# First four attention jobs: keys transposed by VectorE and scratch transfers, increments moved into the projection stream

### What is the reference?

```python
# batch 4, 8 heads, 768 positions, head size 48
f = 1.0 / (1.0 + np.exp(-f_logit))
for t in range(S):
    state = f[:, :, t, :, None] * state + np.einsum('bhd,bhe->bhde', k[:, :, t], v[:, :, t])
    y[:, :, t] = np.einsum('bhd,bhde->bhe', q[:, :, t], state)
# x: 3072 tokens of 384 channels
h = x @ w_in            # 384 x 2048
g = np.maximum(h, 0.0) ** 2
x = g @ w_out           # 2048 x 384
h = x @ w2_in
g = h * np.tanh(np.log1p(np.exp(h)))
out = g @ w2_out
```

### What was edited?

It acts on jobs 0 to 3. TensorE's transposes of their keys and ScalarE's copies of the result are taken out. In their place VectorE transposes each job's keys in 32x32 blocks, in three instructions a job, and SyncE stores the result to the scratch and loads it back, as the later jobs do. The increments of jobs 0 and 1 move from ahead of the first projection to iteration 1, and those of jobs 2 and 3 to iteration 2, each behind the projections there; the state updates move to iterations 2 and 3. The values of jobs 2 and 3 are kept in other buffers, and several waits are added or moved to keep buffers apart.

```diff
...
-        def k_bank(j):
-            return j % 2
-
         def y_bank(j):
...
-            return (3, 3, 6, 6)[j] if j < B else begin[j + 1] % 2
+            return (3, 3, 4, 4)[j] if j < B else begin[j + 1] % 2
...
-        def key_rows(j):
-            return ktT[:, j % 2, 0:NP * R].rearrange("p (n r) -> p n r", r=R)
+        def turned(j):
+
+            place = {1: eb[:, 0, :, :], 3: mb[:, 1, :, :]}.get(j, fb[:, 1, :, :])
+            return place.rearrange("p n t -> p (n t)")
...
         def v_rows(j):
-            return gb[:, j - 2, :].rearrange("p (h c) -> p h c", c=DV) if j in (2, 3) else vb[:, j % 2, :, :]
+            if j in (2, 3):
+                return (eb if j == 2 else pb)[:, 1, :, :].rearrange("p n t -> p (n t)").rearrange("p (h c) -> p h c", c=DV)
+            return vb[:, j % 2, :, :]
...
                         sp.wait_ge(s_["y_done"], j - 1)
-                        sp.wait_ge(s_["kv_done"], min(j - 1, NJ - B))
+                        sp.wait_ge(s_["kv_done"], j - B + 1 if j < B + 2 else min(j - 1, NJ - B))
+                    elif j == 2:
+                        sp.wait_ge(s_["sums_done"], B)
+                    elif j == 3:
+                        sp.wait_ge(s_["pc_ready"], B)
                     t = C * (j // B)
...
             def store_keys(j):
-                sp.wait_ge(s_["turned"], j - B + 1)
-                if j >= B + 2:
-                    sp.wait_ge(kT_in[j % 2], 16 * ((j - B) // 2))
-                sp.dma_start(kt_d[j % 2], turned.rearrange("p b n c -> p (b n c)")).then_inc(s_["kT_kept"], 16)
+                sp.wait_ge(s_["turned"], j + 1)
+                if j >= 2:
+                    sp.wait_ge(kT_in[j % 2], 16 * (j // 2))
+                sp.dma_start(kt_d[j % 2], turned(j)).then_inc(s_["kT_kept"], 16)
             def load_keys(j):
-                sp.wait_ge(s_["kT_kept"], 16 * (j - B + 1))
-                sp.wait_ge(s_["kv_done"], j - 1)
+                sp.wait_ge(s_["kT_kept"], 16 * (j // 2 * 2 + 2 if j < B else j + 1))
+                if j >= 2:
+                    sp.wait_ge(s_["kv_done"], j - 1)
                 sp.dma_start(ktT[:, j % 2, :].rearrange("p (i x) -> p i x", i=4),
...
                     store_keys(j)
+                if k == 1:
+                    load_keys(2)
+                    load_keys(3)
+                if k == 2:
+                    load_v(4)
                 if k == NF - 2:
...
             load_v(2)
-            load_v(3)
             load_w(1)
...
             load_w(2)
+            load_v(3)
             load_k(4)
...
             load_w(3)
-            load_v(4)
+            store_keys(0)
+            store_keys(1)
             load_k(5)
             load_q(5)
+            load_keys(0)
+            load_keys(1)
+            store_keys(2)
+            store_keys(3)
             load_f(5)
...
                 pool.wait_ge(s_["scanned"], j - B + 1)
-                if j < 2 * B - 2:
-                    pool.wait_ge(s_["kT_done"], j - 1 if j < B + 2 else B)
-                if j >= B + 2:
-                    pool.wait_ge(s_["turned"], min(j - 1, NJ - B) - B)
+                pool.wait_ge(s_["turned"], min(j - 1, NJ - B))
                 pool.wait_ge(s_["a_done"], j - 1)
...
                 act.wait_ge(f_in[j % 2], 16 * (j // 2 - 1))
+                if j == B:
+                    act.wait_ge(s_["kT_kept"], 32)
+                if j == B + 1:
+                    act.wait_ge(s_["kv_done"], 3)
                 e = eb[0:R, j % 2, :, :]
...
                 act.wait_ge(s_["pc_ready"], j - 1)
+                if j == B + 1:
+                    act.wait_ge(s_["kv_done"], B)
                 nc.scalar.activation(pb[0:R, j % 2, :, :], e, ACT.Exp, scale=-1.0).then_inc(s_["p_ready"], 1)
                 nc.scalar.activation(ends[0:R, j, :], mb[0:R, j % 2, :, C - 1], ACT.Copy).then_inc(s_["ends_kept"], 1)
-
-            def keys_out(j):
-                act.wait_ge(s_["kT_done"], j + 1)
-                if j >= 2:
-                    act.wait_ge(s_["kv_done"], j - 1)
-                nc.scalar.activation(key_rows(j), ps_k(j), ACT.Copy).then_inc(s_["kT_out"], 1)
...
                     decay(j)
-                if (j := job(k, -4, 0)) is not None:
-                    inverse_decay(j)
                 t = k - NT
...
                     weights_hi(u)
+                if (j := job(k, -4, 0)) is not None:
+                    inverse_decay(j)
                 if 0 <= t - 6 and (t - 6) % NF == NF - 1:
...
             ends_out(1)
-            keys_out(0)
             first_growth(3)
             first_decay(3)
-            keys_out(1)
             x1_hi(0)
...
             weights_hi(1)
-            keys_out(2)
-            keys_out(3)
             weights_hi(2)
...
                     dve.wait_ge(s_["kt_zeroed"], 1)
-                wait(dve, s_["kT_done"], j - 1)
+                wait(dve, s_["turned"], j - 1)
                 wait(dve, s_["a_done"], j - 1)
...
                 dve.wait_ge(s_["ends_kept"], j - 1)
+                if j == B + 1:
+                    dve.wait_ge(s_["kT_kept"], 16 * B)
                 for n in range(NP):
...
                 dve.wait_ge(s_["kt_ready"], j + 1)
-                if j > B:
-                    dve.wait_ge(s_["kT_kept"], 16 * (j - B))
-                nc.vector.transpose(turned.rearrange("p b n c -> p n b c"),
-                                    kt[:, j % 2, :, :].rearrange("p n (c b) -> p n b c", b=4)).then_inc(s_["turned"], 1)
+                if j < 2:
+                    dve.wait_ge(s_["sums_done"], j + 2)
+                if j == 2:
+                    dve.wait_ge(s_["kT_kept"], 32)
+                if j == 3:
+                    dve.wait_ge(s_["ends_kept"], B)
+                if j >= B:
+                    dve.wait_ge(s_["kT_kept"], 16 * j)
+                new = turned(j).rearrange("p (b n c) -> p n b c", b=4, n=NP)
+                if j >= B:
+                    nc.vector.transpose(new, kt[:, j % 2, :, :].rearrange("p n (c b) -> p n b c", b=4)).then_inc(s_["turned"], 1)
+                else:
+                    nc.vector.transpose(new[:, 0::2, :, :], kt[:, j % 2, 0::2, :].rearrange("p n (c b) -> p n b c", b=4))
+                    for n in (1, 3):
+                        swapped = kt[:, j % 2, n, :].rearrange("p (h c b) -> p b h c", h=2, b=4)[:, :, ::-1, :]
+                        ins = nc.vector.transpose(new[:, n, :, :], swapped)
+                    ins.then_inc(s_["turned"], 1)
...
                     g1_lo(k)
+                if k == 2:
+                    state(0)
+                    state(1)
+                if k == 3:
+                    state(2)
+                    state(3)
                 if (j := job(k, 0, 0)) is not None and j < NJ - B:
...
             first_queries(0)
+            turned_keys(0)
+            first_cap(3)
             first_keys(1)
             first_queries(1)
-            first_cap(3)
             mask(0)
...
             mask(1)
+            turned_keys(1)
             first_keys(3)
...
             weights_lo(1)
-            state(0)
-            state(1)
+            turned_keys(2)
             weights_lo(2)
-            state(2)
-            state(3)
+            turned_keys(3)
             for k in range(SPLIT):
...
         def _(pe):
-            def keys(j):
-                pe.wait_ge(s_["kt_ready"], j + 1)
-                pe.wait_ge(s_["p_ready"], j + 1)
-                wait(pe, s_["kT_out"], j - 1)
-
-                for n in (0, 2, 1, 3):
-                    if n % 2 == 1:
-                        for at in (0, HC):
-                            ins = nc.tensor.matmul(ps_k(j)[at:at + HC, n, :], kt[0:R, j % 2, n, HC - at:C - at], ident[0:R, 0:R],
-                                                   start=True, stop=True, skip_group_check=True, tile_position=(0, at))
-                    else:
-                        ins = nc.tensor.transpose(ps_k(j)[:, n, :], kt[0:R, j % 2, n, :], ident[0:R, 0:R])
-                ins.then_inc(s_["kT_done"], 1)
-
             def sums(j):
...
                 if j == B:
-                    pe.wait_ge(s_["s_ready"], B)
+                    pe.wait_ge(s_["s_ready"], 2)
                 for later in range(2):
...
                     pe.wait_ge(s_["xs_split"], j)
+                if j == B:
+                    pe.wait_ge(s_["s_ready"], B)
                 if s > 0:
...
                     return
+                pe.wait_ge(kT_in[j % 2], 16 * (j // 2 + 1))
                 if j < B:
-                    pe.wait_ge(s_["kT_out"], j + 1)
-                    pe.wait_ge(s_["a_out"], 3 if j < 2 else 4)
+                    pe.wait_ge(s_["a_out"], 3)
+                    pe.wait_ge(s_["xs_split"], 1)
                 else:
-                    pe.wait_ge(kT_in[j % 2], 16 * ((j - B) // 2 + 1))
                     pe.wait_ge(s_["r1_ready"], begin[j + 1] + 1)
...
                         v0, v1 = VALUES[i // 2]
```

(21 more changed lines are left out.)

### Where does the old version spend its time?

One profiled execution on the slowest core, in us unless ns is written; L12 is line 12 of the kernel. 1 busy time (PEld: TensorE's weight loads), 2 busy tenths in 40 slices (PEclk: granted clock), 3 DMA queues, 4 the chain that ended last, 5 costly groups with the idle time before them and its releaser, 6 DMA issues.

```text
span 877.0 us, 16149 instructions
## 1 busy us (share of the span) xinstructions
PE 866.4 (99%) x6202; PEld 718.4 (82%) x6202; DVE 611.7 (70%) x1070; ACT 584.5 (67%) x1006; POOL 61.9 (7%) x72
## 2 busy tenths in 40 slices
PE   7899999999999999999999999999999999999998
PEld 6788888888888888888888888888888888888886
DVE  6889545555545454431343899998898898898886
ACT  5776554554555546443666887987877877877874
POOL 1122111112111111100000000000000000000000
PEclk9999999999999999999999999999999999999999
DMA  9566432224223221200333201101001001000001
GB/s 243 173 189 195 127 105 68 69 84 133 93 68 105 68 69 45 82 2 1 109 93 106 72 19 37 37 1 37 36 1 37 37 1 36 37 1 1 36 1 37
DMA packets 35842, 59.01 MB, mean 67 GB/s; under 512 B 3186, under 2 KB 12146, under 8 KB 35762
## 3 DMA queue, kind: packets, MB, share of 16 engines
q1 hardware_dynamic: 35762, 57.95, 21.5%
HBM read 44.30 MB, written 13.63 MB: 66 GB/s over the span
## 4 chain that ended last, share of the span: by engine, by line
PE 98%; DMA 1%; issue 0%; SPq 0%; ACT 0%; DVE 0%; ACTq 0%; DVEq 0%
PE ps L1103 45%; PE ps L1120 45%; PE ps L1075 2%; PE ps L1047 2%; PE ps L1071 2%; DMA work<-fkq 1%; PE ps L1093 1%; PE ps L1031 0%; SPq L295 0%; PE ps L1022 0%; PE ps L1025 0%; SPq L308 0%; ACT work L529 0%; ACT work L568 0%; SPq L317 0%
## 5 line engine op out<-in xcount | busy, mean ns | idle before, releaser
L1103 PE MATMUL ps<-xs,w_hi 128*128 128x512 f32 x1152 | 357.5, 392 | 0.0
L1103 PEld LDWEIGHTS ps<-xs,w_hi 128*128 128x128 f32 x1152 | 214.5, 188 | 45.0 <-issue 0.2
L1103 PE MATMUL ps<-xs,w_lo 128*128 128x512 f32 x576 | 224.3, 389 | 0.0
L1120 PE MATMUL ps<-g_hi,w_hi 128*128 128x512 f32 x576 | 224.1, 389 | 0.0
L1120 PE MATMUL ps<-g_lo,w_hi 128*128 128x512 f32 x576 | 224.1, 389 | 0.0
L1120 PE MATMUL ps<-g_hi,w_lo 128*128 128x512 f32 x576 | 224.1, 389 | 0.0
L868 DVE TENSOR_TENSOR g_lo<-gb,g_hi 128x512 fp32r<-128x512 f32 x96 | 67.9, 708 | 198.7 <-ACT gb L594 198.3
L589 ACT ACTIVATE rb<-ps 128x512 f32<-128x512 f32 x96 | 57.4, 597 | 168.8 <-PE ps L1103 168.8
L1103 PEld LDWEIGHTS ps<-xs,w_lo 128*128 128x128 f32 x576 | 108.1, 188 | 22.9
L1120 PEld LDWEIGHTS ps<-g_hi,w_lo 128*128 128x128 f32 x576 | 108.1, 188 | 22.5
L1120 PEld LDWEIGHTS ps<-g_hi,w_hi 128*128 128x128 f32 x576 | 108.1, 188 | 22.4
(11 more groups left out here) (84 smaller groups left out, 736.5 us busy)
## 6 DMA issues: line engine op xcount, KB each, us to landing
work<-fkq SPq DMA_DIRECT2D x68, 224.0 KB, 3.9
stage<-w SPq DMA_DIRECT2D x24, 384.0 KB, 3.1
work<-v_tok SPq DMA_DIRECT2D x22, 256.0 KB, 4.2
x_scratch<-yo SPq DMA_DIRECT2D x6, 768.0 KB, 4.6
xs<-x_scratch SPq DMA_DIRECT2D x6, 768.0 KB, 4.5
out<-work SPq DMA_DIRECT2D x17, 256.0 KB, 2.1
kt_scratch<-work SPq DMA_DIRECT2D x16, 256.0 KB, 2.7
work<-kt_scratch SPq DMA_DIRECT2D x16, 256.0 KB, 4.6
```

Source lines behind the costliest of these rows:

```text
L1103: ins = nc.tensor.matmul(bank, w[:, f, k * P:(k + 1) * P], xs[:, half, part, k, :], start=k == 0 and i == 0, stop=k == KT - 1 and i == 2)
L1120: ins = nc.tensor.matmul(ps[:, 5 + d, :], w[:, f, cols], g[:, slot, :], start=f == 0 and i == 0, stop=f == NF - 1 and i == 2)
```

### How long did it take before?

| item | value |
| --- | --- |
| median of three runs | 878.16 us |
| the profiled execution's own time | 878.69 us |
| span in the profile | 877.0 us |
| TensorE matmul busy | 866.4 us (99%) |
| VectorE busy | 611.7 us (70%) |
| ScalarE busy | 584.5 us (67%) |
| GpSimd busy | 61.9 us (7%) |
| up projections (L1103) and down projections (L1120) on the chain that ended last | 45% and 45% |
| mean granted TensorE clock | 0.998 of full speed |

### What did the forecast say?

TensorE was taken to bound the kernel, its matmuls busy for 866.4 of 877.0 us. The terms summed as 878.2 - 0.5 + 3.3 = 881.0 us; the forecast was 880.6 us, range 875.8 to 885.0 us.

### Faster or slower?

Run time went up by 0.93%.

The changed kernel takes 886.18 us (median of six runs, 884.49 to 888.96) against 877.58 us before on the same chip: a ratio of 1.0093, 95% interval 1.0070 to 1.0115 (the ratio is taken over all runs; that of the two medians is 1.0098). It is 8.6 us slower by the medians and 8.2 us by the ratio.

A forecast was written before the change was run, and what follows sets the result against it.

The forecast's parts named there:

- a gain of 0.5 us: Around the first up projection: its start moves forward by 2.4 us, and the increments come back into the stream as 1.9 us.
- one pause of 3.3 us: Iteration 2: TensorE waits for the keys of jobs 2 and 3; given as 2.5 to 4.5 us, entered as 3.3 us.
- The start of the first up projection moves forward: End of the head: without ScalarE's copy wait of 1.42 us and 0.97 us of matmuls, the start comes at about 27.4 us.
- The increments cost about 0.5 us a job in the stream: Behind the first up projection: increments removed from the head return to TensorE's stream, 1.9 us in all.
- TensorE reaches the increments of jobs 2 and 3 at about 36.5 us: Iteration 2: reached three up projections, one down projection (2.04 us each) and 1 us of increments after the start.
- The keys land at 39 to 41 us: After VectorE's fourth transpose at about 31.7 us, a store of 2.7 us and a second load of 4.6 us follow.
- The pause is 2.5 to 4.5 us: In TensorE's saturated stream, ahead of the increments of iteration 2: a wait of that size until the keys land.
- its best case: Whole kernel: about 875.5 us if transfers land in time and all 3.5 us of transposes is gained.
- Strongest way to the other side: Transfers fall into the DMA engines' quiet stretch, and the pause ahead of the values goes too: about 875.5 us.

The follow-up runs named there:

- the kernel without the second loads: The changed kernel without the loads of the keys of jobs 2 and 3, their increments using the keys of jobs 0 and 1: 882.90 us, ratio 1.0060.

### Why was the prediction wrong?

**The outcome and its main cause.** The change cost 8.6 us (877.58 to 886.18 us). The eight scratch transfers of keys are the cause: with only these taken away (the increments then multiply a constant), and VectorE's transposes, all waits' places and the moved increments kept, the kernel took 877.90 us against 877.85 us for the kernel before, a ratio of 0.9997 (0.9985 to 1.0008).

**The step that failed.** The forecast was 880.6 us, at most 885.0 us, with a chance of 0.30 for slower by over 0.5%, which is what came. It was a gain of 0.5 us (an earlier start, less the increments put into the stream) against one pause of 3.3 us ahead of the increments of jobs 2 and 3, where TensorE waits for keys. The direction and this reason held. The term that failed is the 3.3 us: it was all that the transfers were to cost, and taking them away gave back the whole 8.6 us. It was too small because the transfers took longer than their medians and hung on one another, and because it had nothing for the half clock behind the pause.

**How the transfers act.** They cost time in four ways, the first three read from the trace of the changed kernel.

1. They fix the time of the increments of jobs 2 and 3. A store (6.39 us), a load (4.22 us), a store (2.08 us) and a load (6.43 us) follow one another from 21.3 to 41.4 us. The up projection behind the last increments started at 41.95 us; in the kernel before, with all increments done by 29.78 us, the same up projection (the fifth group of nine projection matmuls) started at 38.05 us. That is 3.9 us.
2. They hide what was gained ahead of them. The first up projection started at 26.63 instead of 29.78 us, and that bought nothing, since TensorE then waited 2.2 us for keys.
3. The pause is followed by the lower clock: the granted clock was 0.50 from 43 to 45 us, and the up projection there took 3.74 us, where the same up projection took 2.26 us in the kernels without key transfers. That is 1.5 us. From the start of this up projection to the scores of job 4 it is 5.93 us (to 47.88 us) against 4.25 us before (38.05 to 42.30 us), 1.7 us more: the 1.5 us of clock, and 0.2 us that an up projection behind increments takes longer at full clock too (2.26 instead of 2.04 us). With 3.9 us that makes 5.6 of the 5.8 us between the two profiled executions (878.69 and 884.49 us).
4. They hold up what stands behind them, when the pause itself is removed. With the increments of jobs 2 and 3 one iteration later no increment waited for keys, and the time fell by 3.9 us (from 1.0093 to 1.0049 of the kernel before), but ScalarE then waited 2.2 us for a weight tile that was issued behind the key stores, and the scores of job 4 waited 1.6 us for VectorE's work behind it. Without any key transfers neither wait is there.

**The prediction, step by step.** The head is all that runs ahead of the first up projection, the stream what follows.

- *The start of the first up projection moves forward, to about 27.4 us.* Right: 26.63 us.
- *The increments cost about 0.5 us a job in the stream, 1.9 us in all.* Right: 0.88 us for two jobs.
- *TensorE reaches the increments of jobs 2 and 3 at about 36.5 us.* It reached them at 38.7 us (40.42 - 1.71). It came 2.2 us late although it had started 0.8 us early, and 2.7 of these 3 us are the clock: the first two up projections took 6.8 us (26.63 to 33.4 us), where they took 4.13 us in the kernel without key transfers and with idle products, at full clock. Their matmuls followed each other at 0.43 us instead of 0.23 us, at a granted clock of 0.50 until about 32 us. The prediction took full speed for granted, although the change takes TensorE's transposes and increments away from exactly this stretch and leaves idle time in it: before, TensorE was busy for 6.0 of the 6 us from 18 to 24 us, and after for 4.1, most of it at half clock. Idle products (matmuls whose result nobody reads) put into these waits kept the clock at 1.00. What the head's half clock costs in the end is only in part known. In the changed kernel the wait for keys takes much of it up: with the idle products alone that wait grew from 2.2 to 3.3 us, and the kernel took 1.0071 of the time before instead of 1.0093, with intervals that overlap (883.37 us). With the transfers gone, the profiled execution with the products reached the scores of job 4 2.2 us earlier than the one without, but the medians differ by 0.1 us (877.90 and 877.79 us). That fits the mean granted clocks of the twelve runs without the products, 0.994 to 1.000: the executions differ in how much of the head runs at half clock.
- *The keys land at 39 to 41 us.* They landed at 40.4 and 41.4 us, the last 0.4 us past the upper end. The transfers were taken at their medians over the whole kernel before, 2.7 us a store and 4.6 us a load, and most of those ran in quieter stretches (the DMA engines were busy for 0.30 of the time from 100 to 312 us, where the last of the 16 stores left). The spread was there to be read: in the trace before, a store took 2.0 to 4.3 us and a load 3.0 to 7.1 us. Here the DMA engines were busy for 0.86 to 0.93 of the time in 18 to 24 and 36 to 42 us, and the longest store took 6.39 and the longest load 6.43 us. The chain was also taken for VectorE's (fourth transpose at 31.7 us, then store and load). The transpose did end at 31.4 us, as forecast; but the store of job 3 left only at 32.4 us, after the load of job 1 had emptied its scratch slot, and the wait for the first round trip was not in the sum.
- *The pause is 2.5 to 4.5 us.* It was 2.2 us, since TensorE came late. The term that was missing is the 1.5 us of half clock after it. The prediction's own sum was 3.3 - 0.5 = 2.8 us; with the keys at 41.4 instead of 40 us (1.4 us) and the clock behind the pause (1.5 us) it gives 2.8 + 1.4 + 1.5 = 5.7 us, the 5.8 us of the traces. Its numbers are a little loose: the middle of its pause is 3.5 us and not 3.3, its sum is 881.0 us and not the 880.6 us forecast, and 878.2 less 3.5 us is 874.7 us, not the 875.5 us of its best case. None of this would have brought 886 us.
- *Strongest way to the other side: the transfers land in time.* They did not in either of the two kernels that kept both round trips where the change has them (the changed one and the one with idle products). Even with no transfers, and the clock kept up, the scores of job 4 start only 1.0 us earlier than before in the traces (41.3 against 42.3 us): it starts the first up projection 3.0 us earlier, and the increments in the stream pay back 2.1 us (twice 0.81 us, and 0.22 us in the up projection behind each). The median is level (877.79 against 877.85 us).

**What a page would have warned of.** The Trainium skill, in "TensorE: Matmul & The Clock Gate", Part 1, says that the throttled state is the default and that activity releases it. The trace of the changed kernel agrees: the granted clock fell to 0.50 while TensorE stood idle in the head and again just behind the pause, and was 1.00 in the stream from 50 to 800 us. The same part gives 426.7 ns from start to start for a 512-column matmul at the lower level; here three took 1.28 us (groups of three start at 28.05 and 29.33 us), or 427 ns each.

**What stays open.** The traces account for 5.8 us, the medians differ by 8.6 us; that the transfers cause all 8.6 us is shown, how they cause the last 2.8 us is not. More half clock it is not: the profiled execution had the lowest mean granted clock of the six (0.990 at 884.49 us), the other five 0.992 to 0.996 at 884.85 to 888.96 us. The first key store on the chain took 6.39, 6.70, 4.90 and 7.40 us in four kernels that issue it within 0.6 us of the same time, so a slower landing in other executions is likely; no trace of such an execution of the changed kernel was taken.

### What carries over to other kernels?

A scratch round trip that replaces a short on-chip step is priced by the traffic of its own stretch and by the waits that chain it to the round trip before it (a shared scratch slot, a shared buffer), not by the kernel's median landing time; put enough independent work between it and what uses its data, and expect late loads behind it in the same queue too. When work is taken off TensorE ahead of a saturated stream, look at the granted clock of the new gaps and of what follows a pause. An experiment that removes only the last wait of a chain shows the next one; to price a mechanism, take all of it away and keep the order of the rest.

### What did the runs show of the hardware?

- A pause of 2.2 us in two parts (1.71 and 0.52 us), with 0.5 us of small matmuls between them, was followed by about 3 us at half clock. In the kernel with idle products in the head, waits of 2.6 and 0.5 us had the same effect: a granted clock of 0.58 from 40 to 44 us, and 3.45 us for the up projection behind them.
- The clock of the head was not the same in executions with nearly the same gaps: 1.00 from 24 to 32 us in the kernel without the second loads, 0.50 to 32 us in the changed one. And pauses did not always bring the lower clock: in the kernel before, TensorE was busy for only 2.3 of the 5 us from 24 to 29 us, and the granted clock stayed at 1.00.
- A 256 KB store to the scratch took from 2.08 us to 7.40 us from issue to landing; the long ones (6.39 and 7.40 us) were issued while the DMA engines were busy for 0.8 to 0.9 of the time, the short one just after a microsecond in which they were nearly idle (0.06). The share alone does not set it: with the engines busy for 0.91 of the time a store in another kernel took 4.90 us.
